# Hashed attention ahead of two feed-forward nets: scores made once, probabilities transposed by TensorE

## The edit

Attention is written anew. The queries are scaled by 1/8 on GpSimd. The scores are made once, in full, with queries on partitions, into a ring of two PSUM tiles; VectorE takes each row's maximum from the ring and ScalarE's exponential reads the same tile, with the maximum as its bias and the row's sum as a second result. GpSimd adds 1e-9, VectorE inverts, GpSimd multiplies the 128x768 tile by the inverse in place. Rows in which no key matches get 1/768 by two flags. TensorE transposes the float32 probabilities in groups of four 128x128 blocks (nine groups a head), ScalarE writes the high part of a group, VectorE the low part. The values' high and low parts lie side by side as 128 stationary columns, so that one matmul gives both products in the upper and the lower half of the partitions; the two halves are added on GpSimd after DMAs have brought them to the same partitions, once per pair of heads. The low part of the values now meets the low part of the probabilities as well.

Per head TensorE has 24 score matmuls (before 12 + 24), 6 hash matmuls (as before), 24 value matmuls (before 36 + 2) and 36 transposes (before 7 small matmuls). The loops of all engines are written out. The feed-forward nets have the same matmuls, splits and activations; their weights are now read from DRAM again for each block of tokens, into a ring of eight tiles.

```diff
-        def exps(H, j):
-            for c in range(2):
-
-                act.wait_ge(scores_ready, (H.h * QT + j) * 2 + c + 1)
-                sc.activation(probs_t[j % 3][:, c * HALF:(c + 1) * HALF], half[c][:, 0:HALF], ACT.Exp,
-                              scale=SCALE).then_inc(exp_done, 1)
...
+def ring_order():
+    order = [("bits", 0)]
+    for h in range(NH):
+        for t in range(QT):
+            if t == 3 and h + 1 < NH:
+                order.append(("bits", h + 1))
+            order.append(("scores", h * QT + t))
+    return order
...
+def groups_of(u):
+    h, t = divmod(u, QT)
+    return [h * GROUPS + g for g in range(GROUPS) if (4 * g + 3) // QT == t]
+def chunk_of(j):
+    if j < 4:
+        return None
+    n = j - 4
+    h, rest = divmod(n, QT)
+    return (2 * h + rest // 3, rest % 3) if h < NH else None
...
+        x_qk = sbs(2, "x_qk", [XR, 2, SEQ], F32R)
+        y_qk = sbs(2, "y_qk", [P, 2, SEQ], F32R)
+        v_raw = sbs(2, "v_raw", [P, QT, HD])
+        v_two = sbs(2, "v_two", [P, QT, P], F32R)
+        probs_all = sb("probs", [P, NP * SEQ])
+        probs = [probs_all[:, i * SEQ:(i + 1) * SEQ] for i in range(NP)]
+        pt_hi = sb("pt_hi", [P, QT * QT, P], F32R)
+        pt_lo = sb("pt_lo", [P, QT * QT, P], F32R)
...
+        ring = [psum(f"ring{i}", [P, 2, 512]) for i in range(2)]
+        trans = [psum(f"trans{i}", [P, 512]) for i in range(2)]
+        out_acc = [psum(f"out_acc{i}", [P, 512]) for i in range(2)]
+        hid = [ring[0][:, i] for i in range(2)]
+        acc = [ring[1][:, 0], ring[1][:, 1], trans[0], trans[1]]
...
+            def bring_together(h):
+                sp.wait_ge(out_read, 2 * h + 2)
+                pair = h // 2
+                if h % 2 == 0:
+                    if pair:
+                        sp.wait_ge(sum_done, pair)
+                    sp.dma_start(rest[own(h)], even[pair % 2][other(h)]).then_inc(rest_even, 16)
+                else:
+                    sp.wait_ge(rest_even, pair * 16 + 16)
+                    sp.dma_start(rest[own(h)], odd[other(h)]).then_inc(rest_odd, 16)
...
+            def scale_queries(h):
+                pool.wait_ge(raw_loaded[h % 2], h // 2 * 16 + 16)
+                g.tensor_scalar(raw[h % 2][:], raw[h % 2][:], q_scale[:], 1.0, ALU.mult, ALU.mult
+                                ).then_inc(scaled, 1)
+            def split_low(h):
+                pool.wait_ge(hi_done, h + 1)
+                if h:
+                    pool.wait_ge(parts_placed[(h - 1) % 2], ((h - 1) // 2 + 1) * 96)
+                    pool.wait_ge(z_ready, h)
+                g.tensor_tensor(lo[:], raw[h % 2][:], words(hi[:]), ALU.subtract).then_inc(lo_done, 1)
...
+            def flags(u):
+                at = slice(u, u + 1)
+                pool.wait_ge(max_done, u + 1)
+                g.tensor_scalar(huge[:, at], neg_max[:, at], MASKED, 1e30, ALU.is_ge, ALU.mult
+                                ).then_inc(flags_done, 1)
+                g.tensor_scalar(flat[:, at], neg_max[:, at], MASKED, 1.0 / SEQ, ALU.is_ge, ALU.mult
+                                ).then_inc(flags_done, 1)
+            def denominator(u):
+                at = slice(u, u + 1)
+                pool.wait_ge(exp_done, u + 1)
+                pool.wait_ge(flags_done, 2 * u + 2)
+                g.tensor_scalar(denom[:, at], den[:, at], 1e-9, huge[:, at], ALU.add, ALU.add
+                                ).then_inc(denom_done, 1)
+            def normalise(u):
+                at = slice(u, u + 1)
+                pool.wait_ge(inv_done, u + 1)
+                g.tensor_scalar(probs[u % NP], probs[u % NP], inv[:, at], flat[:, at], ALU.mult, ALU.add
+                                ).then_inc(norm_done, 1)
+            def values_low(h):
+                pool.wait_ge(v_hi_done, h + 1)
+                to = v_two[h % 2][:, :, other(h)]
+                g.tensor_tensor(to, v_raw[h % 2][:], words(v_two[h % 2][:, :, own(h)]), ALU.subtract
+                                ).then_inc(v_lo_done, 1)
+            def add_rest(pair):
+                pool.wait_ge(rest_odd, pair * 16 + 16)
+                pool.wait_ge(odd_moved, pair * 16 + 16)
+                g.tensor_tensor(even[pair % 2][:], even[pair % 2][:], rest[:], ALU.add).then_inc(sum_done, 1)
+            def x_low(pair):
+                pool.wait_ge(x_hi_done, pair + 1)
+                cols = pair_cols(pair)
+                g.tensor_tensor(x_lo[:, cols], even[pair % 2][:], words(x_hi[:, cols]), ALU.subtract
+                                ).then_inc(x_lo_done, 1)
...
+            for i in range(NU + 1):
+                h, t = divmod(i, QT)
+                if i < NU:
+                    flags(i)
+                if i >= 1:
+                    normalise(i - 1)
+                if i < NU:
+                    denominator(i)
+                    if t == 0 and h + 1 < NH:
+                        split_low(h + 1)
+                    if t == 2:
+                        values_low(h)
+                    if t == 3 and h % 2 and h >= 3:
+                        add_rest((h - 3) // 2)
+                    if t == 4 and h + 2 < NH:
+                        scale_queries(h + 2)
+                    if t == 5 and h % 2 and h >= 3:
+                        x_low((h - 3) // 2)
+                    if i == NU - 2:
+                        wi_low(0)
...
+            def exponential(u):
+                at = slice(u, u + 1)
+                act.wait_ge(max_done, u + 1)
+                if u >= NP:
+                    act.wait_ge(trans_ready, groups_of(u - NP)[-1] + 1 + (1 if (u - NP) % 2 == 0 else 0))
+                sc.activation(halves(probs[u % NP]), ring[PLACE["scores", u] % 2][:, :, 0:HALF], ACT.Exp,
+                              bias=neg_max[:, at], accum_out=den[:, at]).then_inc(exp_done, 1)
+            def turned_high(n):
+                act.wait_ge(trans_ready, n + 1)
+                h, g = divmod(n, GROUPS)
+                if h:
+                    act.wait_ge(pv_ready, 2 * (h - 1) + (1 if 4 * g + 3 < 18 else 2))
+                sc.activation(pt_hi[:, 4 * g:4 * g + 4], trans[n % 2][:].rearrange("p (a n) -> p a n", a=4), ACT.Copy
+                              ).then_inc(pt_hi_done, 1)
...
+            split_high(0)
+            for i in range(NU + LAG):
+                h, t = divmod(i, QT)
+                if i >= LAG:
+                    for n in groups_of(i - LAG):
+                        turned_high(n)
+                if i < NU:
+                    exponential(i)
+                if t == 0 and h + 1 < NH:
+                    split_high(h + 1)
+                if t == 1 and h < NH:
+                    values_high(h)
+                if t == 1 and 2 <= h:
+                    read_out(2 * (h - 2) + 1)
+                if t == 4 and 1 <= h < NH:
+                    read_out(2 * (h - 1))
+                if t == 4 and h % 2 and 3 <= h < NH:
+                    x_high((h - 3) // 2)
+                if i == NU - 3:
+                    wi_high(0)
...
+            def row_max(u):
+                dve.wait_ge(scores_ready, u + 1)
+                vec.tensor_reduce(neg_max[:, u:u + 1], ring[PLACE["scores", u] % 2][:, :, 0:HALF], AX.XY, ALU.max,
+                                  negate=True).then_inc(max_done, 1)
+            def inverse(u):
+                dve.wait_ge(denom_done, u + 1)
+                vec.reciprocal(inv[:, u:u + 1], denom[:, u:u + 1]).then_inc(inv_done, 1)
+            def turned_low(n):
+                g = n % GROUPS
+                dve.wait_ge(pt_hi_done, n + 1)
+                vec.tensor_tensor(pt_lo[:, 4 * g:4 * g + 4], trans[n % 2][:].rearrange("p (a n) -> p a n", a=4),
+                                  words(pt_hi[:, 4 * g:4 * g + 4]), ALU.subtract).then_inc(pt_lo_done, 1)
...
+            hash_bits(0)
+            for i in range(NU + LAG):
+                h, t = divmod(i, QT)
+                if i < NU:
+                    if t == 3 and h + 1 < NH:
+                        hash_bits(h + 1)
+                    row_max(i)
+                if 1 <= i <= NU:
+                    inverse(i - 1)
+                if i >= LAG:
+                    for n in groups_of(i - LAG):
+                        turned_low(n)
...
+            def free_slot(n):
+                if n >= 2:
+                    what, k = RING[n - 2]
+                    pe.wait_ge(exp_done if what == "scores" else bits_done, k + 1)
+            def hash_proj(h):
+                n = PLACE["bits", h]
+                free_slot(n)
+                pe.wait_ge(lo_done, h + 1)
+                for c in range(2):
+                    cols = slice(c * HALF, (c + 1) * HALF)
+                    for k, (w, a) in enumerate(((0, hi), (1, hi), (0, lo))):
+                        m = mm(ring[n % 2][:, c, 0:HALF], proj_w[:, w], a[:, cols], start=k == 0, stop=k == 2)
+                m.then_inc(z_ready, 1)
+            def scores(u):
+                h, t = divmod(u, QT)
+                n = PLACE["scores", u]
```

(133 more changed lines are left out.)

1204 lines of the change are left out of this document (336 added, 868 removed).

## The program it belongs to

```
# q, k, v: (2, 8, 768, 64); proj: (64, 6)
q_bits, k_bits = (q @ proj > 0), (k @ proj > 0)         # 6 bits: a bucket of 64
mask = q_bucket[..., :, None] == k_bucket[..., None, :]
scores = where(mask, 0.125 * q @ k.T, -1e9)
scores = scores - max(scores, axis=-1)
attn = exp(scores); attn = attn / (sum(attn, axis=-1) + 1e-9)
x = (attn @ v) as (1536 tokens, 512)
h = x @ w_in1;  g = s * relu(h)**2 + b;       x = g @ w_out1      # 512 -> 2048 -> 512
h = x @ w_in2;  g = h * clip(h + 3, 0, 6)/6;  out = g @ w_out2    # 512 -> 2048 -> 512
```

## Where the time went without the edit

| what | value |
|---|---|
| time, median of 3 runs | 832.06 us (831.99 to 832.78) |
| time of the profiled execution | 830.34 us |
| its span | 828.4 us |
| TensorE matmul busy | 793.0 us (96%), 3733 matmuls |
| TensorE weight load busy | 676.9 us (82%) |
| VectorE busy | 403.2 us (49%), 541 instructions |
| ScalarE busy | 453.1 us (55%), 763 instructions |
| GpSimd busy | 408.8 us (49%), 304 instructions |

### Profiler output for the unedited kernel

One profiled execution on the slowest core, in us unless ns is written; L12 is line 12 of the kernel. 1 busy time (PEld: TensorE's weight loads), 2 busy tenths in 40 slices (PEclk: granted clock), 3 DMA queues, 4 the chain that ended last, 5 costly groups with the idle time before them and its releaser, 6 DMA issues.

```text
span 828.4 us, 11849 instructions
## 1 busy us (share of the span) xinstructions
PE 793.0 (96%) x3733; PEld 676.9 (82%) x3733; DVE 403.2 (49%) x541; ACT 453.1 (55%) x763; POOL 408.8 (49%) x304
## 2 busy tenths in 40 slices
PE   2999899999999999999999999999999999999998
PEld 1899798988988878888888888888888888888886
DVE  6787989889889532245222332223222322232222
ACT  1478777977877844445444544445444444444443
POOL 5356564656564564455444444444444444444442
PEclk9999999999999999999999999999999999999999
DMA  4544654455443256000000033220000100010001
GB/s 115 160 102 114 153 129 102 119 146 130 103 110 80 61 173 201 0 1 1 0 0 0 25 102 101 99 79 1 0 0 0 52 0 0 0 51 0 0 0 51
DMA packets 30395, 53.08 MB, mean 64 GB/s; under 512 B 8976, under 2 KB 11024, under 8 KB 30368
## 3 DMA queue, kind: packets, MB, share of 16 engines
q1 hardware_dynamic: 30368, 52.73, 23.0%
HBM read 29.41 MB, written 3.24 MB: 39 GB/s over the span
## 4 chain that ended last, share of the span: by engine, by line
PE 81%; DVE 11%; issue 3%; ACT 2%; DMA 1%; SPq 0%; POOL 0%; DVEq 0%; ACTq 0%
PE ring L1118 32%; PE out_acc L1144 8%; PE ring L1147 8%; PE ring L1144 8%; PE out_acc L1147 8%; PE out_acc L765 6%; PE ring L719 3%; DVE neg_max L508 3%; PE half L743 2%; PE half L745 2%; DVE probs_lo L550 2%; PE ring L703 1%; PE ring L730 1%; DVE pair_t L561 1%; DVE v_lo L535 1%
## 5 line engine op out<-in xcount | busy, mean ns | idle before, releaser
L972 POOL TENSOR_TENSOR wo_lo<-w_out,wo_hi 128x512 fp32r<-128x512 f32 x96 | 124.0, 1292 | 281.3 <-ACT wo_hi L1005 281.3
L435 POOL TENSOR_TENSOR probs_lo<-probs_t,probs_hi 128x768 fp32r<-128x768 f32 x64 | 120.8, 1888 | 126.2 <-ACT probs_hi L632 126.0
L1118 PE MATMUL ring<-x_hi,wi_hi 128*128 128x512 f32 x384 | 150.6, 392 | 1.2 <-DVE x_lo L567 1.2
L1118 PE MATMUL ring<-x_lo,wi_hi 128*128 128x512 f32 x384 | 150.4, 392 | 0.0
L1118 PE MATMUL ring<-x_hi,wi_lo 128*128 128x512 f32 x384 | 149.6, 390 | 0.0
L1018 ACT ACTIVATE act_raw<-ring 128x512 f32<-128x512 f32 x96 | 57.5, 599 | 145.9 <-PE ring L1118 145.8
L967 POOL TENSOR_TENSOR wi_lo<-w_in,wi_hi 128x512 fp32r<-128x512 f32 x96 | 125.7, 1309 | 1.1 <-ACT wi_hi L1000 1.1
L1067 DVE SCALAR_TENSOR_TENSOR act_raw<-act_raw,ring 128x512 f32<-128x512 f32 x48 | 33.0, 688 | 161.7 <-ACT act_raw L1018 161.7
L1064 DVE SCALAR_TENSOR_TENSOR act_raw<-act_raw,s_col 128x512 f32<-128x512 f32 x48 | 39.7, 827 | 140.4 <-ACT act_raw L1018 140.4
L627 ACT ACTIVATE probs_t<-half 128x384 f32<-128x384 f32 x192 | 83.2, 485 | 24.5 <-PE half L745 23.7
L1005 ACT ACTIVATE wo_hi<-w_out 128x512 fp32r (+1 forms) x96 | 60.7, 632 | 64.8 <-PE out_acc L1147 37.1
(11 more groups left out here) (115 smaller groups left out, 1489.2 us busy)
## 6 DMA issues: line engine op xcount, KB each, us to landing
w_in<-in_w_in SPq DMA_DIRECT2D x32, 256.0 KB, 2.7
w_out<-in_w_out SPq DMA_DIRECT2D x32, 256.0 KB, 2.9
qk_raw<-in_qk SPq DMA_DIRECT2D x16, 384.0 KB, 3.7
x_qk<-qk_hi SPq DMA_DIRECT2D x30, 192.0 KB, 4.2
y_qk<-qk_hi SPq DMA_DIRECT2D x30, 192.0 KB, 4.7
y_qk<-qk_lo SPq DMA_DIRECT2D x30, 192.0 KB, 4.1
v_raw<-in_v SPq DMA_DIRECT2D x16, 192.0 KB, 3.6
inv_rows<-inv_dram SPq DMA_DIRECT2D x16, 192.0 KB, 3.5
```

What stands on the lines that cost most here:

```text
L435: g.tensor_tensor(probs_lo[j % 3][:], probs_t[j % 3][:], words(probs_hi[j % 3][:]), ALU.subtract).then_inc(probs_lo_pool, 1)
L972: nc.gpsimd.tensor_tensor(wo_lo[par][:], tile(w_out, f), wo_hi[par][:].bitcast(F32), ALU.subtract).then_inc(wo_lo_done, 1)
L1118: m = mm(hid[par][:], a[par][:, w], c[:, x], start=n == 0, stop=n == 3 * KT - 1)
```

## Forecast, written ahead of the run

Four chained engines needing 2.2 to 2.7 us a tile plus 0.3 of handovers give 2.9 against 2.75: 14 us more over 96 tiles. With start and drain, 832 plus 10 is 842 us, range 804 to 882.

## Measured

New time over old: 1.0402, so slower.

The changed kernel takes 865.44 us (median of 4 runs, 863.99 to 867.88) against 832.11 us before: a ratio of 1.0402, 95% interval 1.0377 to 1.0426. It is 33 us slower where 10 were forecast. The span of its profiled execution is 863.6 us, 35.2 us more than before.

The account below looks back on a forecast made before the run.

Parts of the forecast that it names:

- That TensorE is relieved: Attention: TensorE, pacing at 2.75 us a tile before, then needs 2.1 to 2.9 us a tile.
- The transposes: Attention, TensorE: 36 added per head, each between 0.06 us (a third of a wide matmul) and 0.19 us.
- GpSimd's share: Attention: GpSimd gets the new burden, 2.6 us a tile in all, 3.3 at worst.
- the normalisation of a 128x768 tile: Attention, GpSimd: put at 1.2 us, between a memset's 0.76 and a two-input operation's 1.89.
- the three operations on a 128x1 column: Attention, GpSimd: three small operations add about 0.4 us a tile.
- The five passes over whole tiles: Attention, GpSimd: the splits, sums and scaling of a head, about 1.0 us a tile.
- The handovers: Attention: four engines chained in program order through a score ring of two tiles; 0.3 us a tile allowed.
- The drain before the nets: End of attention, before the feed-forward nets: a little longer than before, with no separate size given.
- The old pace: Old attention: TensorE sets 2.75 us a tile, from 87 matmuls a head at 0.19 us over six tiles.
- The start "a little shorter": Start of attention: a little shorter than before, with no separate size given.
- the nets "keep their rate": Feed-forward nets, the other 530 us or so: matmuls left alone, rate unchanged.
- The sum: Whole kernel: attention 14 us more over 96 tiles, start and drain included 832 plus 10, 842 us.

## Afterwards

### Why the prediction was wrong

The main cause of the outcome is GpSimd. The changed kernel takes 865.44 us where the old one takes 832.11, since GpSimd is given about 3.0 us of work, gaps and DMA waits for each of 96 tiles, where the old attention ran at 2.69 us a tile (from its first exponential to its last); and at the end the same engine stands waiting for the last heads' DMA with the feed-forward weights in line behind it. With the three single-column operations moved to VectorE the kernel took 841.19 us, with the order at the end changed as well 830.49 us, and with a pair's sum also put one tile later 822.56 us, 1.4% below the old kernel.

- **That TensorE is relieved.** Right. The forecast named no single engine as the limit; it gave TensorE 2.1 to 2.9 us a tile, GpSimd 2.6 and the chain through all of them 0.3 on top. TensorE was busy 50 us of 60, and leaving out 34 us of its matmuls gave 4.7 us, though at a lower granted clock (0.84 to 0.87, with them 0.89 to 0.90), so that alone does not settle it; one more 128x1 flag on GpSimd, with nothing changed on TensorE, cost 11.7 us. The transposes, forecast between 0.06 and 0.19 us, follow each other at 0.10 us (0.79 us from the first of eight to the next matmul).
- **GpSimd's share.** The mechanism was seen and its size missed. The forecast put the normalisation of a 128x768 tile at 1.2 us; it is 0.99. It put the three operations on a 128x1 column at "about 0.4" us together; they show 0.75 us (0.23, 0.22 and 0.31), and with the gaps around them they take 1.0 us of the 1.99 that a tile without other passes takes. This is the first step that failed: a term 0.6 too low, with the normalisation 0.2 too high. The five passes over whole tiles come to 0.93 us a tile (1.84, 1.0, 0.91 and half of 1.83 twice, over six tiles), where "about 1.0" was said. The total is 2.9, and 0.14 of waiting for the pairs' DMA (10.4 us in 220) on top; measured from maximum to maximum are 3.005 us (3.16 in the middle, where every pass falls and the gaps beside the passes come on top), where the forecast had 2.6 for GpSimd and 2.9 for the pace. The forecast took the 0.4 from no row. The trace before had a 100x1 operation of GpSimd at 0.185 us, which three times over is 0.56 before any gap is counted.
- **The handovers.** 0.3 us a tile were allowed on top of the busiest engine. While GpSimd was full there were nearly none: its normalisation never waited. So the pace of 2.9 came near 3.005 by luck: GpSimd 0.3 too low and handovers 0.3 too high cancel. Waits between the engines became real only when GpSimd was relieved. Moving the two flags to VectorE, 0.51 us of GpSimd a tile, gave 0.18 us a tile in time (17.6 us over 96 tiles), and one flag more, 0.17 us, cost 0.12.
- **The drain before the nets, "a little longer".** This is the second step that failed, and the larger share of the miss. It was worth 16 us of the nets' time, and 3.8 us more lie between the last exponential and the nets' first matmul than before. TensorE stood for 7.2 us in three pauses (1.8, 4.5 and 0.9) behind GpSimd's queue; after each of three restarts, including that of the first unit, about seven matmuls took 3.1 us instead of 1.6, 4.5 us in all; and the last tiles' transposes and value products, 6 us of TensorE, now lie behind the first unit's, where the old kernel had 1.4 us left. These add to 16.3 us, by spans it was 15.9. With the last pair's sum moved behind three more units' weights, and the second unit's split ahead of the last tiles, the kernel took 856.29 us: the three pauses and two of the restarts, 10.2 us by this count, were gone, and the nets' matmuls took 10.0 us less. The diff showed the order plainly: the sum ahead of the third unit's weights, waiting for a DMA behind the last read-out. The forecast priced the engines' work per tile and looked at no queue at the end.
- **The old pace.** The forecast took 2.75 us a tile, from 87 matmuls a head at 0.19 us (the trace has 88: 8 small ones, not 7). In the middle of attention that holds: 132 half-tile exponentials in 180 us are 2.73 a tile. From the first to the last exponential (32.4 to 288.9 us) it was 2.69, so over all 96 tiles there were about 6 us more to lose than was reckoned.
- **The start "a little shorter" and the nets "keep their rate".** The start was right in direction and too small: for start and drain together the forecast took 4 us off, and the first exponential alone came 14.4 us earlier (18.0; before 32.4), as no head's maxima are made ahead of it. The nets' rate was right: 1743 matmuls in 400 us of the nets against 1739.
- **The sum.** Forecast were 14 us more for the pace of attention, 4 less for start and drain, and 10 in all. By the spans it was 30 more for the pace, 14.4 less for the start, and 3.8 and 16 more at the seam: 35. The pace was 16 us dearer (10 by the new pace, 6 by the old one), the seam cost 20 where almost nothing was allowed, and the start gave back about 10 more than was counted on, which is luck.

What paces attention once GpSimd is relieved is open. At 2.62 us a tile TensorE is busy 54 us of 60, VectorE 54, ScalarE 49 and GpSimd 42; leaving out the flags, up to 0.28 us of VectorE a tile, changed nothing (820.1 against 818.22 us). Leaving out 34 us of TensorE's matmuls gave 5 us at a slower pace, 2.74, where the granted clock fell with it (from 0.97 to 1.00 to 0.89 to 0.94); it was not tried at 2.62. A chain through the score ring of two tiles would fit this, but that is not shown: a deeper ring was not tried.

### What to carry to other kernels

When small operations are dealt to an engine, price each by the shortest instruction that the trace shows on that engine and count the gap to its neighbour: here three operations on one column cost GpSimd as much as a pass over 768. Where stages follow each other with every engine in program order, read each queue across the seam and ask what stands in front of the next stage's first work; an item that waits for a DMA and is needed late belongs behind it. And a rebuilt stage that comes out slower may still be the better one: moving 1 us a tile off the full engine and changing one order turned 4% slower into level, and two more placements into 1.6% faster.

### What the runs showed of the hardware

- A one-input pass over 128x768 took GpSimd 0.91 to 0.99 us, a two-input pass 1.83 us; the second is 1.9 times the first. The Trainium skill's GPSIMD Engine Reference, Engine selection, says that two-input operations are about twice as slow as VectorE's and one-input ones "roughly line-rate". In the kernel before, two-input subtractions over 128x768 took VectorE 0.96 us in the quickest groups and 1.33 us in the mean of the 32 of `probs_lo`, and GpSimd 1.89 us in the mean of its 64 of `probs_lo`: 2.0 and 1.4 times, so the skill's ratio is met only by the quickest. No run here has a one-input pass on both engines.
- A 128x1 operation took GpSimd 0.21 to 0.31 us and the same operations 0.13 to 0.20 us on VectorE. Of three independent ones in a row on GpSimd the second starts 0.31 us after the first and the third 0.17 us after the second.
- An exponential with the row's sum as a second result shows as two instructions on ScalarE, 0.90 us and a read of the accumulator of 0.20 us, for 128x768.
- TensorE's granted clock in attention was 0.89 to 0.94 when GpSimd set the pace and TensorE was busy 50 us of 60, and 1.00 with the same transposes at the fastest pace, busy 53 to 54 us of 60. With the flags alone on VectorE it was 0.97 to 1.00 at 50 to 52 us of 60, so these rows do not tie the clock to the busy time alone. After pauses of 1.8, 3.9 and 4.5 us about seven matmuls followed each other at 0.43 us, then again at 0.23: about the ratio of the two levels, 1.2 and 2.4 GHz.
